# Attention with pooled keys and two feed-forward layers on one core: layer 2 without loops, block ends regrouped, pooling moved

**Profile.** How to read it: one execution, slowest core, us unless ns; L and a number is a source line. 1 busy time by engine, 2 the same in 40 slices (tenths; PEclk the granted TensorE clock), 3 DMA queues, 4 the chain that set the end, 5 groups by cost and what they waited for, 6 DMA issues and landing times.

```text
span 1789.0 us, 25084 instructions
## 1 busy us (share of the span) xinstructions
PE 1721.2 (96%) x10480; PEld 1572.3 (88%) x10480; DVE 875.8 (49%) x1745; ACT 543.4 (30%) x1141; POOL 160.5 (9%) x136
## 2 busy tenths in 40 slices
PE   4999999999999999999999999999999999899998
PEld 4999999999999999999999888778877888788887
DVE  6585675766856758567644232323232333232222
ACT  3433333333333333333335222212221222122221
POOL 4710011001100110011016000000000000000000
PEclk8999999999999999999999999999999999899999
DMA  5411012011111021101024000100100010101000
GB/s 172 150 58 64 22 32 77 26 40 52 39 64 39 14 77 35 69 14 40 14 84 149 31 21 27 41 8 1 47 18 31 1 47 1 48 0 48 1 24 24
DMA packets 47635, 78.25 MB, mean 44 GB/s; under 512 B 3488, under 2 KB 19872, under 8 KB 47520
## 3 DMA queue, kind: packets, MB, share of 16 engines
q1 hardware_dynamic: 47520, 76.56, 13.1%
HBM read 57.67 MB, written 18.87 MB: 43 GB/s over the span
## 4 chain that ended last, share of the span: by engine, by line
PE 87%; DVE 8%; ACT 2%; issue 1%; DMA 1%; POOL 0%; SPq 0%; DVEq 0%
PE acc_ps L496 41%; PE h_ps L487 30%; PE att_ps L487 6%; PE score_ps L487 5%; PE score_ps L511 2%; DVE v_sum L857 1%; PE score_ps L531 1%; DVE bent L815 1%; DVE g_lo L808 1%; PE att_ps L523 1%; DVE v_tail L879 1%; DVE h_ps L821 1%; DVE prob L893 1%; DVE row_sum L900 1%; DVE row_max L885 1%
## 5 line engine op out<-in xcount | busy, mean ns | idle before, releaser
L496 PE MATMUL acc_ps<-g_hi,wout_hi 128*128 128x288 f32 (+1 forms) x1600 | 538.1, 336 | 12.4 <-issue 6.4
L496 PE MATMUL acc_ps<-g_hi,wout_lo 128*128 128x288 f32 (+1 forms) x1600 | 527.0, 329 | 9.8 <-issue 9.8
L496 PE MATMUL acc_ps<-g_lo,wout_hi 128*128 128x288 f32 (+1 forms) x1600 | 526.4, 329 | 0.0
L487 PE MATMUL h_ps<-x_hi,win_hi 128*128 128x288 f32 (+1 forms) x1312 | 420.2, 320 | 17.5 <-DVE g_lo L808 14.0
L487 PE MATMUL h_ps<-x_lo,win_hi 128*128 128x288 f32 (+1 forms) x1312 | 413.2, 315 | 0.0
L487 PE MATMUL h_ps<-x_hi,win_lo 128*128 128x288 f32 (+1 forms) x1312 | 413.2, 315 | 0.0
L496 PEld LDWEIGHTS acc_ps<-g_hi,wout_hi 128*128 128x128 f32 x1600 | 301.2, 188 | 50.1 <-issue 18.2
L496 PEld LDWEIGHTS acc_ps<-g_lo,wout_hi 128*128 128x128 f32 x1600 | 301.4, 188 | 22.6
L496 PEld LDWEIGHTS acc_ps<-g_hi,wout_lo 128*128 128x128 f32 x1600 | 301.2, 188 | 22.7
L487 PEld LDWEIGHTS h_ps<-x_hi,win_hi 128*128 128x128 f32 x1312 | 246.2, 188 | 34.2 <-DVE g_lo L808 17.6
L487 PEld LDWEIGHTS h_ps<-x_lo,win_hi 128*128 128x128 f32 x1312 | 246.4, 188 | 11.1
(11 more groups left out here) (121 smaller groups left out, 1728.2 us busy)
## 6 DMA issues: line engine op xcount, KB each, us to landing
stage<-kT SPq DMA_DIRECT2D x16, 576.0 KB, 5.8
q_sb<-qT SPq DMA_DIRECT2D x16, 576.0 KB, 3.9
x2T_scratch<-prob SPq DMA_DIRECT2D x16, 576.0 KB, 3.4
x_lo<-x2T_scratch SPq DMA_DIRECT2D x9, 1024.0 KB, 7.0
yT<-out_sb SPq DMA_DIRECT2D x9, 1024.0 KB, 5.0
stage<-v SPq DMA_DIRECT2D x8, 1024.0 KB, 8.7
stage<-w_in SPq DMA_DIRECT2D x8, 1024.0 KB, 5.1
stage<-w_out SPq DMA_DIRECT2D x8, 1024.0 KB, 5.4
```

The costliest lines, as they stand in the source:

```text
L487: last = nc.tensor.matmul(h_bank(j, layer)[:, 0:WIDTH[layer]], w[:, c, j * P:(j + 1) * P], x[:, c, 0:WIDTH[layer]], start=(c == 0 and i == ...
L496: last = nc.tensor.matmul(acc_ps[:, m, 0:WIDTH[layer]], w[:, j, m * P:(m + 1) * P], g[:, j % GRING, 0:WIDTH[layer]], start=(j == 0 and i = ...
```

**Timings so far.**

- median of 3 runs: 1788.97 us (1787.32 to 1791.28)
- profiled execution: 1790.92 us, its span 1789.0 us
- PE busy: 1721.2 us, 96% of the span
- DVE busy: 875.8 us, 49%
- ACT busy: 543.4 us, 30%
- POOL busy: 160.5 us, 9%
- mean granted clock of PE: 0.99

**Computes.**

```python
k_p = k.reshape(B, H, Sp, pool, D).mean(axis=3)        # B=8, H=8, 576 positions, D=64, pool=8
v_p = v.reshape(B, H, Sp, pool, D).mean(axis=3)        # 72 keys
attn = softmax(scale * q @ k_p.T);  x = attn @ v_p     # -> x: 4608 tokens x 512
h = x @ w_in                                           # 512 -> 2048
g = where(h >= 1, h, where(h <= -1, 0, (h + 1)**2 / 4))
x2 = g @ w_out                                         # 2048 -> 512
h2 = x2 @ w_in2;  y = (h2 - tanh(h2)) @ w_out2
```

**Change tried.** Five things are done.

1. **Layer 2 is written out**: the loop of four passes becomes four copies of its body on PE, ACT, DVE and SP.
2. **Block ends on PE**: the last three steps of a block are second products 13, 14, 15 in a row; then come the waits for the next block's x, and first products 0, 1, 2 of the next block in a row; then the wait for the copied sums.
3. **Banks**: in layer 1 h(2) of a block lies in `att_ps`, h(0) and h(1) in the banks of `h_ps`, and from h(3) on the two banks alternate again (h(3) where h(0) was). At the very start first product 2 no longer waits for g(0).
4. **The copies of the sums** stand in DVE's and ACT's iteration 14, behind split_gate(15) or round_gate(15), ahead of the work on the next block's h(0).
5. **Pooling**: in even blocks from block 2 on, the key pieces are at steps 8 to 11, and value sums 0 and 1 of the same batch are at the block's end, just ahead of the copies; the odd blocks from block 3 on then have sums at 0, 1, 3, 4 and place at step 5. Block 0 keeps its key pieces at steps 11 to 14, and block 1 its old steps for the values.

```diff
         def h_bank(j, layer):
-            return [h_ps[:, 0], h_ps[:, 1], score_ps, att_ps][j % (2 if layer == 1 else 4)]
+            banks = [h_ps[:, 0], h_ps[:, 1], score_ps, att_ps]
+            if layer == 2:
+                return banks[j % 4]
+            return att_ps if j == 2 else banks[j % 2 if j < 2 else (j + 1) % 2]
...
-            with pe.Fori(BATCH, BATCH + BLOCKS2 // 2) as b:
+            for b in range(BATCH, BATCH + BLOCKS2 // 2):
...
@@ PE, block_body
                     j = s + LAG
-                    if j < FT or not last:
-                        nxt = j >= FT
-                        if s == FT - LAG:
...
-                        pe.wait_ge(g_split, t0 + j - 3 if layer == 2 or (switch and j >= FT + 2) else t0 + j - 1)
-                        first_product(j % FT, (0 if switch else 1 - par) if nxt else par, 2 if switch and nxt else layer)
+                    if j < FT:
...
+                        if layer == 2 and j >= 4:
+                            pe.wait_ge(g_split, t0 + j - 3)
+                        if layer == 1 and j >= 5:
+                            pe.wait_ge(g_split, t0 + j - 1)
+                        first_product(j, par, layer)
...
                 if not last:
+                    if att is not None:
+                        pe.wait_ge(x1_split, PAIRS * (att + 1))
+                    else:
+                        pe.wait_ge(x2_split, 2 * (blk + 2 - BLOCKS))
+                    if switch:
+                        pe.wait_ge(w_split, NW + 1)
+                    for j in range(LAG):
+                        first_product(j, 0 if switch else 1 - par, 2 if switch else layer)
                     pe.wait_ge(acc_read_act, 2 * blk + 2)
                     pe.wait_ge(acc_read_dve, 2 * blk + 2)
...
@@ ACT, block_body
                     j = s + 2
+                    if j == FT:
+                        copy_sums(blk, layer)
                     if j < FT or not last:
                         bend(t0 + j, j % FT, 2 if switch and j >= FT else layer)
...
-                copy_sums(blk, layer)
...
@@ DVE
-            def values(b, s):
-                for i in {0: (0,), 1: (1,), 2: (2,), 4: (3, 4), 5: (5,)}.get(s, ()):
+            def values(b, s, second):
+                late = {0: (0,), 1: (1,), 2: (2,), 4: (3, 4), 5: (5,)}
+                early = {0: (2,), 1: (3,), 3: (4,), 4: (5,)}
+                for i in (late if second else early).get(s, ()):
                     sum_v(b, i)
-                if s == 6:
+                if s == (6 if second else 5):
                     place_v(b)
...
-                    if s == FT - 1:
-                        copy_sums(blk, layer)
...
                     j = s + 2
+                    if j == FT:
+                        if pool_k_of is not None and not first:
+                            sum_v(pool_k_of, 0)
+                            sum_v(pool_k_of, 1)
+                        copy_sums(blk, layer)
...
-                        for piece in {11: (0,), 12: (1,), 13: (2,), 14: (3,)}.get(s, ()):
+                        piece = s - (11 if first else 8)
+                        if 0 <= piece < 4:
                             pool_k(pool_k_of, piece)
```

24 lines of the change are left out of this document (8 added, 16 removed).

**Estimate beforehand.** PE, busy 96% of its span, was taken to bound the kernel. Terms -24.1 - 7.9 + 0.8 - 5.5 - 1.3 = -38.0 us took 1788.97 to 1751.0 us, own range 1747 to 1756 (0.66), wider range 1744 to 1758.

**Outcome.** Change in run time: -2.4%.

| | before | changed |
|---|---|---|
| median | 1789.87 us (4 runs, 1787.32 to 1791.28) | 1746.28 us (4 runs, 1745.49 to 1748.94) |
| profiled execution, its span | 1790.92, 1789.0 | 1748.94, 1747.0 |
| PE busy | 1721.2 us, 96% | 1709.3 us, 98% |
| POOL busy | 160.5 us | 167.7 us |

The ratio is 0.9759, 95% interval 0.9747 to 0.9771: faster by 43.6 us, where 38.0 were forecast. In the profiled executions the spans differ by 42.0 us. The changed kernel's was the slowest of its four runs.

What follows compares the result with a forecast made beforehand.

Steps and rivals of the forecast that it cites:

- the placing is not held: Rival, odd blocks: DVE's placing is not delayed by POOL's multiplication, 4.9 us more gained, 1746 us; chance 0.14.
- Part 1: Layer 2 written out: the pauses at loop jumps and the slow matmuls behind them go, -24.1 us.
- pauses in straight code: Rival: written-out layer 2 still pauses as often as the loop did, 1775 us; chance 0.05.
- code that stalls PE: Rival: layer 2's written-out instructions are fetched anew and stall PE in every block, 1815 us; chance 0.03.
- Part 2: Block ends of layer 1: second product 0 no longer late for ACT's copies of the sums, 14 x 0.56, -7.9 us.
- Part 3: Three second products in a row at block ends: gates ready in time, cover 0.56 us in layer 1, 0 us.
- Part 4: Block 0, key pieces kept at steps 11 to 14: 1.4 us waiting for g(15) against 0.56 saved, +0.8 us.
- Part 5: Keys at steps 8 to 11: pieces fit DVE's idle time ahead of split_gate, 0 us, at most 0.2 x 6.
- Part 6: Odd blocks 3 to 13, values moved: shorter wait for split_gate(9), placing held by POOL, 0.92 each, -5.5 us.
- the other end: Upper bound of the odd blocks' gain, 1.7 us in each of 6 blocks: 10 us.
- Part 7: Switch in block 15: layer 2's weights loaded earlier, -2.3, g(15) late at the end, +1.0; -1.3 us.
- the gate chain is late at block ends: Rival: each of 14 block ends loses 0.5 us more, 7 us come back, 1758 us; chance 0.12.

Runs made afterwards that it cites:

- second profile of the changed kernel: The changed kernel run once more with nothing altered, in the same group as the fastest version: 1746.58 us, ratio 0.9758.
- the transfers later: Kernel before, loop kept, with layer 2's store of y and load of the next x issued about 30 us into the next block: 1777.60 us, ratio 0.9938.
- the kernel with one jump: Changed kernel with layer 2 as a loop of two passes of four blocks instead of written out: 1749.86 us, ratio 0.9779.

**Why the prediction was right, and where it was off.**

The forecast was 1751.0 us with a range of 1744 to 1758; 1746.3 lies in it. It lies just outside the forecast's own range of 1747 to 1756, and on the number of the rival "the placing is not held", whose mechanism is also the one that the traces show. The parts for layer 2, the block ends and the switch had the right mechanism; the part for the odd blocks had not. That the total came so near is in part luck: the gains in odd and even blocks were 6.7 us larger than forecast, and in the profiled execution 3.1 us more than forecast were lost at the start and in block 0.

- **Part 1, -24.1:** measured -24.1 by starts, in the changed kernel and alone. Counting starts and not idle time made the term: the idle was only 16.2. Two rivals fall with it, pauses in straight code and code that stalls PE; the latter was priced at 8.0 us a jump, of which 3.8 to 4.6 belonged to the transfers.
- **Part 2, -7.9:** the gain is 0.66 per end, not 0.56. The mechanism was right; the restart of PE behind a wait, 0.11 us, was left out, about 1.5 us over 14 ends. That the copies had to move with the regrouping was seen, its price was not: without it, +30.8.
- **Part 3, 0:** right, cover 0.57 us. It holds only with the pooling moved (+23.4 without) and with the third bank (+17.5 without).
- **Part 4, +0.8:** measured +1.2. The wait of 1.10 us at second product 15 was foreseen (1.3); the 0.33 us at the next second product 0, the chain's lateness handed on to g(0), was not. The first product 2 at the start brought nothing, as forecast: in the second profile of the changed kernel second product 0 waits 1.06 us for weights instead.
- **Part 5, 0:** right about the new places. What it missed is a gain: the old places had cost PE 0.24 us in each even block, visible only as spacing.
- **Part 6, -5.5:** this is the step that failed, and it makes most of the miss. The pooling moved brings 1.60 us in an odd block, not 0.92, so 9.6 us in six, near the other end, 10. The step took from the 1.71 us of L879 that DVE is the one held; with a row of overlapping operations it is POOL that waits, to the end of the row. The rule of the Trainium skill (SBUF — State Buffer, "Who interferes with whom") that the two kinds of operation exclude each other agrees with the rows shown (2.39, 1.72 and 1.64 instead of 1.15 us); the prediction went wrong in deciding by recorded starts 0.04 us apart which of them is the later one.
- **Part 7, -1.3:** measured -1.6; the wait at the end of block 15 was 0.70 where 0.9 was expected. The 1.6 holds against a block 15 at full clock; against one with the lower clock behind the wait of 2.1 us (60.35) the gain is 3.1.

The rival "the gate chain is late at block ends" did not happen in the changed kernel, and is what the experiments with one part undone show. Between the two profiled executions 42.1 us were gained where 38.1 were forecast. The odd blocks gave 6 x 0.78 = 4.7 us more than forecast, the even ones 6 x 0.34 = 2.0, blocks 14 and 15 0.4; the start and block 0 took 3.1 back. The start and block 0 together took 107.5 us in this profile and 105.0 in the second one of the same kernel.

**What to carry to other kernels.**

Measure an engine that is nearly always busy by the spacing of its starts: a start that came 0.19 us late and the restart behind each wait stood in no table here, and slow matmuls behind a pause look like work. Compare single blocks only at the same granted clock. When a producer's steps are drawn together, everything that stood between the gates on the other queues moves into the critical stretch, so here the copies, the pooling and the banks had to move in the same edit. Before pricing a jump in a loop, look at what the DMA engines carry when it is taken: here that made about half of its price.

**What the runs showed of the hardware that was not expected.**

- **POOL beside a row of DVE operations.** DVE operations with two SBUF inputs that overlap (the next starts 0.07 or 0.08 us ahead of the other's end) kept a waiting POOL operation out from first to last: 2.39 instead of 1.15 us. Where they stood 0.02 us apart (the value split) or 0.13 us apart with the held memset between, POOL came in, and DVE's next took 1.71, or 1.50 instead of 0.75 us. Waiting is recorded as duration, so the start times don't tell who is first: POOL's was 0.03 us the earlier in both cases of the placing. Why DVE came first there is open.
- **A memset of two columns as a separator.** Starting at partition 0 it changed nothing (1745.65 us), starting at partition 32 it made the gap. The Trainium skill (VectorE: DVE Perf Modes, "Two Vector instructions with no wait between them") has an operation whose output starts in another quadrant than the last one's held until all earlier ones have finished; the two timelines agree, with the next part starting at 354.95 ahead of the first one's end at 355.02, and the memset at 358.66 behind 358.61.
- **Pauses at a jump.** The first pause was 1.95 to 2.31 us and the second 2.80 to 3.65 with 2 MB of transfers under way; with the transfers later 1.83 to 2.12, then 0.64, none and 0.93; one of 2.46 in the kernel with one jump. Whether the small second pauses are other queues' fetches was not tried.
- **The clock behind a wait of 2 us.** After the same wait of 2.3 us in block 0, and of 2.1 us in block 15, the granted clock fell to its lower level in some executions and not in others, and the block took 1.5 to 1.6 us longer when it fell.
- **Left open:** why PE's wait for the first weights in block 0 is 2.3 us in some profiles and 3.6 in others of the same kernel, and what decides whether the clock falls there.
